# Dividing GpSimd's long instructions, and moving two pieces of its work at the hand-over between two feed-forward layers

### What is the reference?

```python
attn = softmax(where(q_cluster == k_cluster, scale * q @ k.T, -1e9))
x = (attn @ v)                        # [1536, 512]
h = x @ w_in                          # first layer, d_ff 2048
g = where(h >= 1, h, where(h <= -1, 0, (h + 1) ** 2 / 4))
x = g @ w_out1
xn = x / sqrt(mean(x * x) + 1e-6) * rms_g
g = xn @ w_gate                       # second layer, d_ff 1536
out = (g * sigmoid(g) * (xn @ w_val)) @ w_out2
```

### What does the change do?

- GpSimd's low part of a weight pair is made in eight instructions of 224 columns, not four of 448; its high part in four of 448, not one of 1792. The low part of an output weight comes in two instructions of 256 columns, not one of 512; a token sum in two halves of 256 columns, not one of 512. The semaphore counts follow.
- The high part of weight pair 10 is rounded by ScalarE, in one instruction, between its `copy_corner(24)` and `sums_hi(1)`; GpSimd's `high_up(10)` is gone.
- `high_out(10)` and `low_out(10, 0)` stand ahead of `t_sum(5, 0, 1)`, not behind it.

```diff
-        PIECES = 4
+        PIECES = 8
+        HIGH_PIECES = 4
 
         def out_pieces(q):
-            return 2 * q if q < NP1 else 2 * NP1 + q - NP1
+            return 4 * q if q < NP1 else 4 * NP1 + 2 * (q - NP1)
...
                     if j in T_SUM:
-                        act.wait_ge(t_sums, 4 * TURN[prep] + T_SUM[j])
+                        act.wait_ge(t_sums, 8 * TURN[prep] + 2 * T_SUM[j])
...
+            def weights_hi(q):
+                s = q % 3
+                act.wait_ge(up_summed, 4 * q + 4)
+                act.activation(wh[s][:, :, :, :].rearrange("p j k m -> p (j k m)"), wraw[s][:, :, :, :].rearrange("p j k m -> p (j k m)"),
+                               ACT.Copy).then_inc(up_high, HIGH_PIECES)
...
             t_hi(4, 0, 1)
             copy_corner(24)
+            weights_hi(10)
             sums_hi(1)
             silu(24)
...
             def high_up(q):
                 s = q % 3
                 pool.wait_ge(up_summed, 4 * q + 4)
-                pool.tensor_scalar(wh[s][:, :, :, :], wraw[s][:, :, :, :], 1.0, 0.0, ALU.mult, ALU.add).then_inc(up_high, 1)
+                cols = WE // HIGH_PIECES
+                hi, raw = (x[s][:, :, :, :].rearrange("p j k m -> p (j k m)") for x in (wh, wraw))
+                for i in range(HIGH_PIECES):
+                    o = slice(i * cols, (i + 1) * cols)
+                    pool.tensor_scalar(hi[:, o], raw[:, o], 1.0, 0.0, ALU.mult, ALU.add).then_inc(up_high, 1)
 
             def low_up(q, first, count):
                 s = q % 3
                 cols = WE // PIECES
                 hi, lo, raw = (x[s][:, :, :, :].rearrange("p j k m -> p (j k m)") for x in (wh, wl, wraw))
-                pool.wait_ge(up_high, q + 1)
-                for i in range(first, first + count):
+                pool.wait_ge(up_high, HIGH_PIECES * (q + 1))
+                for i in range(2 * first, 2 * (first + count)):
                     o = slice(i * cols, (i + 1) * cols)
                     pool.tensor_tensor(lo[:, o], raw[:, o], hi[:, o].bitcast(F32), ALU.subtract).then_inc(up_split, 1)
...
                 else:
                     i = (q - NP1) % NO2
-                    pool.tensor_tensor(o2l[i][:, :], o2raw[i][:, :], o2h[i][:, :].bitcast(F32), ALU.subtract).then_inc(out_split, 1)
+                    for o in (slice(0, DM // 2), slice(DM // 2, DM)):
+                        pool.tensor_tensor(o2l[i][:, o], o2raw[i][:, o], o2h[i][:, o].bitcast(F32), ALU.subtract)\
+                            .then_inc(out_split, 1)
...
+            def in_halves(out, minuend, subtrahend):
+                for k in range(KH):
+                    pool.tensor_tensor(out[:, k], minuend[:, k], subtrahend[:, k], ALU.subtract).then_inc(t_sums, 1)
...
-                    pool.tensor_tensor(t[:, 1], part(c, 1, 1), part(c, 0, 1), ALU.subtract).then_inc(t_sums, 1)
+                    in_halves(t[:, 1], part(c, 1, 1), part(c, 0, 1))
                 elif k == 1:
-                    pool.tensor_tensor(t[:, 2], part(c, 0, 1), part(c, 0, 0), ALU.subtract).then_inc(t_sums, 1)
+                    in_halves(t[:, 2], part(c, 0, 1), part(c, 0, 0))
                 elif k == 2:
-                    pool.wait_ge(t_sums, 4 * TURN[prep] + 2)
-                    pool.tensor_tensor(t[:, 3], part(c, 1, 1), t[:, 2], ALU.subtract).then_inc(t_sums, 1)
+                    pool.wait_ge(t_sums, 8 * TURN[prep] + 4)
+                    in_halves(t[:, 3], part(c, 1, 1), t[:, 2])
...
             sum_up(10)
-            high_up(10)
             high_out(8)
             t_sum(4, 0, 1)
             t_sum(4, 1, 1)
...
             t_sum(4, 3, 1)
-            t_sum(5, 0, 1)
             high_out(10)
             low_out(10, 0)
+            t_sum(5, 0, 1)
             t_sum(5, 1, 1)
```

More of the change, by code:

```diff
@@ L1276, in first_t @@
                     if j in T_SUM:
-                        act.wait_ge(t_sums, T_SUM[j])
+                        act.wait_ge(t_sums, 2 * T_SUM[j])
                     else:
@@ L2052, in t_lo @@
                     if j in (2, 3):
-                        dve.wait_ge(t_sums, 4 * TURN[prep] + j + 1)
+                        dve.wait_ge(t_sums, 8 * TURN[prep] + 2 * j + 2)
                     dve.tensor_tensor(tl[c][:, j], t_source(c, j), th[c][:, j].bitcast(F32), ALU.subtract).then_inc(t_low, 1)
@@ L2531, in fill_up @@
                 high_up(q)
-                low_up(q, 0, PIECES)
+                low_up(q, 0, PIECES // 2)
             def high_out(q):
@@ L2548, in low_out @@
                     i = q % 2
-                    pool.tensor_tensor(o1l[i][:, e, :], o1raw[i][:, e, :], o1h[i][:, e, :].bitcast(F32), ALU.subtract)\
-                        .then_inc(out_split, 1)
+                    for o in (slice(0, DM // 2), slice(DM // 2, DM)):
+                        pool.tensor_tensor(o1l[i][:, e, o], o1raw[i][:, e, o], o1h[i][:, e, o].bitcast(F32), ALU.subtract)\
+                            .then_inc(out_split, 1)
                 else:
                     i = (q - NP1) % NO2
-                    pool.tensor_tensor(o2l[i][:, :], o2raw[i][:, :], o2h[i][:, :].bitcast(F32), ALU.subtract).then_inc(out_split, 1)
+                    for o in (slice(0, DM // 2), slice(DM // 2, DM)):
+                        pool.tensor_tensor(o2l[i][:, o], o2raw[i][:, o], o2h[i][:, o].bitcast(F32), ALU.subtract)\
+                            .then_inc(out_split, 1)
             def fill_out(q):
@@ L2572, in one_t_sum @@
                         pool.wait_ge(x_scaled, KT * (c + 1))
-                    pool.tensor_tensor(t[:, 1], part(c, 1, 1), part(c, 0, 1), ALU.subtract).then_inc(t_sums, 1)
+                    in_halves(t[:, 1], part(c, 1, 1), part(c, 0, 1))
                 elif k == 1:
-                    pool.tensor_tensor(t[:, 2], part(c, 0, 1), part(c, 0, 0), ALU.subtract).then_inc(t_sums, 1)
+                    in_halves(t[:, 2], part(c, 0, 1), part(c, 0, 0))
                 elif k == 2:
-                    pool.wait_ge(t_sums, 4 * TURN[prep] + 2)
-                    pool.tensor_tensor(t[:, 3], part(c, 1, 1), t[:, 2], ALU.subtract).then_inc(t_sums, 1)
-                else:
-                    pool.wait_ge(t_sums, 4 * TURN[prep] + 3)
-                    pool.tensor_tensor(t[:, 5], part(c, 1, 0), t[:, 3], ALU.subtract).then_inc(t_sums, 1)
+                    pool.wait_ge(t_sums, 8 * TURN[prep] + 4)
+                    in_halves(t[:, 3], part(c, 1, 1), t[:, 2])
+                else:
+                    pool.wait_ge(t_sums, 8 * TURN[prep] + 6)
+                    in_halves(t[:, 5], part(c, 1, 0), t[:, 3])
             def second_t_sum(j, r):
@@ L2607, in early @@
                 if fixed == 3:
-                    low_up(0, 0, PIECES)
+                    low_up(0, 0, PIECES // 2)
                 if fixed == NH - 6:
@@ L2646, in values_and_output @@
                         if fixed == NH - 2:
-                            pool.wait_ge(up_high, 2)
+                            pool.wait_ge(up_high, 2 * HIGH_PIECES)
                         elif fixed is None or fixed + 1 < NH:
@@ L2652, in values_and_output @@
                         else:
-                            pool.wait_ge(out_split, 4)
+                            pool.wait_ge(out_split, 8)
                         pool.wait_ge(output_half_moved[1 - u], filled(n - 1, 1 - u, 1))
```

### What did one profiled run look like?

One profiled execution on the slowest core, in us unless ns is written; L12 is line 12 of the kernel. 1 busy time (PEld: TensorE's weight loads), 2 busy tenths in 40 slices (PEclk: granted clock), 3 DMA queues, 4 the chain that ended last, 5 costly groups with the idle time before them and its releaser, 6 DMA issues.

```text
span 804.5 us, 15368 instructions
## 1 busy us (share of the span) xinstructions
PE 793.7 (99%) x5339; PEld 729.8 (91%) x5339; DVE 640.2 (80%) x1215; ACT 489.1 (61%) x897; POOL 407.5 (51%) x362
## 2 busy tenths in 40 slices
PE   8999999999999999999999999999999999999998
PEld 7999999999988989988999999888999999999997
DVE  7989999989988886666666689997777887878666
ACT  4888888889987876665655678767432222222221
POOL 3143443265578965725444456954494763919000
PEclk9999999999999999999999999999999999999999
DMA  6755475465441102000200200200200202100102
GB/s 159 171 153 135 109 172 127 112 171 122 102 111 46 37 2 79 27 1 27 79 1 27 79 1 28 81 26 2 66 27 2 79 1 64 29 27 27 45 32 83
DMA packets 67491, 53.65 MB, mean 67 GB/s; under 512 B 30432, under 2 KB 55456, under 8 KB 67424
## 3 DMA queue, kind: packets, MB, share of 16 engines
q1 hardware_dynamic: 66320, 52.16, 24.8%
q10 hardware_dynamic: 1104, 0.62, 0.3%
HBM read 27.30 MB, written 3.15 MB: 38 GB/s over the span
## 4 chain that ended last, share of the span: by engine, by line
PE 90%; DVE 4%; ACT 2%; issue 2%; DVEq 0%; ACTq 0%
PE ps L950 34%; PE ps L978 15%; PE ps L992 12%; PE ps L773 8%; PE ps L756 8%; PE ps L723 5%; PE ps L726 4%; PE ps L819 1%; PE ps L820 1%; PE ps L740 1%; DVE gl L2026 1%; PE ps L796 1%; DVE tl L2054 0%; DVE hid L2021 0%; DVE sq L2065 0%
## 5 line engine op out<-in xcount | busy, mean ns | idle before, releaser
L950 PE MATMUL ps<-th,wh 128*128 128x256 f32 x840 | 238.8, 284 | 2.2 <-DVE pair L1957 1.6
L950 PE MATMUL ps<-tl,wh 128*128 128x256 f32 x840 | 237.7, 283 | 0.0
L950 PE MATMUL ps<-th,wl 128*128 128x256 f32 x840 | 237.7, 283 | 0.0
L950 PEld LDWEIGHTS ps<-th,wh 128*128 128x128 f32 x840 | 161.0, 192 | 5.5 <-DVE pair L1957 1.8
L950 PEld LDWEIGHTS ps<-tl,wh 128*128 128x128 f32 x840 | 161.0, 192 | 1.9
L950 PEld LDWEIGHTS ps<-th,wl 128*128 128x128 f32 x840 | 161.0, 192 | 0.0
L2527 POOL TENSOR_TENSOR wl<-wraw,wh 128x448 fp32r<-128x448 f32 x80 | 106.3, 1355 | 1.3
L1816 DVE TENSOR_SCALAR_CACHE_REDUCE sf<-ps 128x768 f32<-128x768 f32 x96 | 91.3, 953 | 13.9 <-PE ps L726 11.7
L1825 DVE TENSOR_TENSOR ptl<-ps,pth 128x512 fp32r<-128x512 f32 x144 | 94.8, 683 | 5.1 <-ACT pth L1199 4.7
L1199 ACT ACTIVATE pth<-ps 128x512 fp32r<-128x512 f32 x144 | 83.0, 591 | 24.2 <-PE ps L773 17.4
L1209 ACT ACTIVATE pbuf<-sf,minn 128x768 f32<-128x768 f32 x96 | 89.1, 930 | 2.7 <-DVE sf L1816 1.4
(11 more groups left out here) (165 smaller groups left out, 1778.6 us busy)
## 6 DMA issues: line engine op xcount, KB each, us to landing
k<-atile SPq DMA_DIRECT2D x30, 192.0 KB, 3.2
q<-atile SPq DMA_DIRECT2D x28, 192.0 KB, 3.4
o1raw<-in_moe_w_out SPq DMA_DIRECT2D x8, 512.0 KB, 3.7
vnat<-in_v SPq DMA_DIRECT2D x16, 192.0 KB, 3.2
wraw<-in_moe_w_in SPq DMA_DIRECT2D x24, 128.0 KB, 2.4
moved<-osb SPq DMA_DIRECT2D x16, 192.0 KB, 3.8
wraw<-in_moe_w_val SPq DMA_DIRECT2D x24, 128.0 KB, 2.7
o2raw<-in_moe_w_out SPq DMA_DIRECT2D x12, 256.0 KB, 3.0
```

What stands on the lines that cost most here:

```text
L950: last = pe.matmul(dst[:, 0:HC], a[w][:, j, kt, :], b[c][:, j, kt, :], start=(opened and kt == 0 and i == 0), stop=(kt == KH - 1 and i == ...
```

### What were the times without the change?

| | before |
|---|---|
| time, median of 3 runs | 807.66 us (807.52 to 808.34) |
| the profiled execution | 806.25 us, span 804.5 us |
| TensorE (PE) busy | 793.7 us, 99% of the span |
| VectorE (DVE) busy | 640.2 us, 80% |
| ScalarE (ACT) busy | 489.1 us, 61% |
| GpSimd (POOL) busy | 407.5 us, 51% |
| TensorE's granted clock | 1.0 over the span |

### What was predicted before the run?

The prediction took TensorE to bound the kernel, idle 10.8 us of a span of 804.5 us. Gains of 1.3 and 0.5 us at the hand-over summed to 1.8 us, giving 805.9 us, within 804.7 to 808.0 us.

### Faster or slower?

Change in run time: +1.1%.

The changed kernel takes 816.12 us (median of 5 runs, 814.04 to 818.0) against 808.19 us for the kernel before (median of 5 runs, 807.52 to 808.34); the ratio estimated from the runs is 1.0111, with a 95% interval of 1.0099 to 1.0123 (the two medians by themselves give 1.0098). The profiled execution took 814.04 us, with a span of 812.2 us.

A forecast was written before the change was run, and what follows sets the result against it.

The forecast's parts named there:

- the hand-over: Stretches of 6 us from 521 and from 542 us, where TensorE idles 1.55 and 1.02 us, 2.57 us to win.
- outside the hand-over GpSimd works with slack: Rest of the kernel: TensorE hardly waits there, so the extra instructions cost and bring next to nothing.
- The sum: Total gain forecast, 1.8 us: 1.3 us from the idle time near 521 us and 0.5 us at 542 us.
- VectorE waits behind a whole GpSimd instruction: VectorE subtractions starting inside a GpSimd instruction: halves cut such a wait by about half, some 0.5 us each.
- ScalarE's copy of pair 10: Ahead of `sumh`: the 1,792-column high part takes ScalarE about 2 us and fits its free gap of 2.88 us.
- the 0.9 us forecast: After ScalarE's copy of pair 10: `sumh` can start about 0.9 us earlier, when ScalarE is free.
- GpSimd was also to wait for this copy: At pair 10: GpSimd waits for ScalarE's high part and leaves VectorE alone for over a microsecond.
- The gain at the hand-over: Near 521 and 542 us: 1.8 us won of TensorE's 2.57 us of idle time.
- the first gap: TensorE's idle 1.55 us in the 6 us from 521 us: VectorE reaches the next step's products some 1.3 us earlier.
- The second: TensorE's idle 1.02 us in the 6 us from 542 us: 0.5 us of it taken as gain.
- The other side: VectorE slows GpSimd, late ScalarE copy delays `sumh`: costs about 1 us, ends at 808.7 us; slower by over 0.2%: 0.08.

### Why was the prediction wrong?

**The main cause.** Dividing the weight pairs' high and low parts on GpSimd made each pair about 1.3 us longer, 21.4 us becoming 24.1 us for two pairs back to back, where GpSimd had only 0.26 us of slack before TensorE needed the second pair. TensorE then waited for a pair's low part three times in the profiled execution, at the hand-over 1.45 us and later 2.22 and 2.38 us. The step behind the first wait ran mostly at the lower clock and took 6.75 us, where a step behind a wait took 5.27 us at full clock. At the hand-over the slack had been 2.9 us; it went as the low part was done 3.8 us later (531.22 us, 527.40 us before), while TensorE no longer idled 1.55 us ahead of it. With only the weight pairs divided the kernel took 816.89 us, 1.1% above the kernel before; with the whole change but the pairs undivided it took 807.47 us, the same as before within 0.13%. With nothing divided and only a copy of 1.2 to 1.4 us added for each pair it took 815.48 us, 1.0% more, so it is GpSimd's time that does it.

**The step that failed: outside the hand-over GpSimd works with slack, so the extra instructions cost next to nothing.** The prediction gave no row for that slack. GpSimd's share of busy time, 51%, and its long idle times look like it, but they stand ahead of a load that can't come earlier, because its buffer is free only once TensorE has done an older pair; from that load on GpSimd worked without a pause until 0.26 us before TensorE's step. The page's 40 slices hide this, and 22.53 us of idle time just ahead of the stretch look like reserve. Two rows would have told it: the end of the low part in the kernel before, 595.76 us, and the start of TensorE's step, 596.02 us. The second place is alike: the last low part of before ends at 743.61 us and TensorE's matmul starts at 743.85 us.

```profile
738.35 5.26 POOL L2527 TENSOR_TENSOR wl<-wraw,wh 128x448 fp32r<-128x448 f32 x4
...
743.85 0.29 PE L950 MATMUL ps<-th,wh 128*128 128x256 f32 x1
```

**A cost left out: an instruction's own.** The sum took no term for added instructions, neither outside the hand-over nor at it. The shortest durations give 163 ns for each added low piece and 180 ns for each added high piece, 1.2 us for a pair. The rows for it stood in the profile of before: the high part's copy took 1.69 us at its shortest for 1,792 columns and the output weight's copy 0.62 us for 512, so 1,280 more columns cost 1.07 us, 0.84 ns each, and 0.19 us belong to no column.

**The mechanism that was right: VectorE waits behind a whole GpSimd instruction.** The prediction said that a subtraction of VectorE that starts inside a GpSimd instruction waits until that one ends, and that halves would shorten this. It did: the longest VectorE subtraction of token operands read from x (the `tl` from `xr`) fell from 1,783 to 1,227 ns, VectorE's busy time from 640.2 to 629.4 us.

```profile
L2054 DVE TENSOR_TENSOR tl<-xr,th x12: 677/684/1783, 283.7 to 559.5; 128x512 fp32r<-128x512 f32 x12
```

```profile
L2062 DVE TENSOR_TENSOR tl<-xr,th x12: 675/804/1227, 285.1 to 562.2; 128x512 fp32r<-128x512 f32 x12
```

The Trainium skill, "SBUF — State Buffer", section "SBUF: two separate sides", calls the port pair that VectorE and GpSimd share "an **exclusive lock**, not a bandwidth split", held for the whole instruction; these rows agree. But VectorE's median there rose from 684 to 804 ns: the waits became shorter and more common.

**ScalarE's copy of pair 10.** Forecast at about 2 us in a gap of 2.88 us; it took 1.69 us. Its end set the start of the `sumh` copy: VectorE's squares were ready at 517.47 us, and `sumh` began only at 518.03 us, as the copy ended. That is 0.76 us earlier than the 518.79 us of before, near the 0.9 us forecast. VectorE's squares and ScalarE's copies after:

```profile
516.71 0.76 DVE L2073 TENSOR_TENSOR sq<-sq 128x512 f32<-128x512 f32 x1
```

```profile
516.43 1.69 ACT L1422 ACTIVATE wh<-wraw 128x1792 fp32r<-128x1792 f32 x1
518.03 0.61 ACT L1429 ACTIVATE sumh<-sq 128x512 fp32r<-128x512 f32 x1
```

GpSimd was also to wait for this copy and leave VectorE alone for over a microsecond. It did not: it worked on without a pause and came to pair 10's low part only at 521.06 us, 2.9 us after the copy's end.

**The gain at the hand-over.** The prediction took 1.8 us out of TensorE's 2.57 us of idle time there, 1.3 us from the first gap and 0.5 us from the second. The first gap did close, all 1.55 us, with the two moves alone and also with only the weight pairs divided, so it cannot be put down to the moves only; with the added copy and nothing else changed it stayed, at 1.63 us. The second grew from 1.02 us to 1.20 us, with the moves alone to 1.33 us (and 0.49 us ahead of it), and with the moves and the halved token sums and output weights to 1.66 us: time won at the first gap was partly waited for again 20 us later, behind VectorE's work on the step. Why that chain did not get shorter was not tried. So in the two kernels without a wait for a weight pair 0.7 and 0.9 us of idle time were won of the 1.8 us, under 0.12% of the time, and the ratios 0.9993 (0.998 to 1.0006) and 1.0002 (0.9991 to 1.0013) don't resolve it.

**The other side.** The prediction's own way to a slower kernel had GpSimd slowed by more and shorter instructions, as it was, but by VectorE coming between them, where 2.4 of the 2.7 us are the added instructions' own cost. It then laid the price on ScalarE's copy and the hand-over, at 1 us, and not on the weight pairs.

**The sum as it was.** Compared step by step, TensorE was already 1.4 us later as the hand-over began. Which part of the change that belongs to, if any, stays open: with the whole change but the pairs undivided TensorE was 2.1 us later at the same matmul, at full clock and in a kernel as fast as before. With the two moves alone it was 2.3 us later, some 1.5 us of it because the clock fell once near 20 us. The rows, for before, after, the pairs undivided and the moves alone:

```profile
497.41 0.17 PE L1001 MATMUL ps<-ones,sumh 128*128 128x2 f32 x1
```

```profile
498.85 0.17 PE L1002 MATMUL ps<-ones,sumh 128*128 128x2 f32 x1
```

```profile
499.52 0.17 PE L1002 MATMUL ps<-ones,sumh 128*128 128x2 f32 x1
```

```profile
499.72 0.17 PE L1001 MATMUL ps<-ones,sumh 128*128 128x2 f32 x1
```

The hand-over added 1.2 us net, the wait near 600 us 2.5 us and the one near 751 us 2.6 us, each with some 0.25 us for a restart (42 matmuls in 5.27 us behind a wait, 5.03 us otherwise). That makes the 7.7 us between the two spans.

### What carries over to other kernels?

An engine's slack is not its idle share: for each thing that a busier engine waits for, take the end of its making and the start of its use, and follow its making back to what starts it; here 51% busy went with 0.26 us of slack. Dividing instructions to let another engine in has a price for each added one, so count it along that chain first, and divide only where the other engine is the one waited for. A wait of TensorE can cost more than its length, since the clock may fall behind it (some 1.5 us more behind several of the waits here).

### What did the runs show of the hardware?

- By the shortest durations, the GpSimd instructions of this kernel have 0.16 to 0.19 us that belong to no column, beside 2.2 ns a column for an fp32 subtraction ((1,133 - 648) / 224) and 0.84 ns for a copy.
- TensorE's clock fell to its lower level behind waits of 1.45, 2.60, 2.21, 2.89, 2.28 and 2.84 us, the first in the changed kernel, the next three with only the pairs divided and the last two with the added copy. Five of the steps behind them took 6.75 or 6.76 us and the one behind 2.60 us 7.70 us, where 5.27 us is a step behind a wait at full clock. In the changed kernel's profiled execution it stayed at 1.00 behind waits of 2.22 and 2.38 us, in the kernel before behind one of 1.55 us, and with the added copy behind one of 1.63 us. With the two moves alone it fell near 20 us (0.60 from 20 to 24 us), where the longest idle time just before was 0.40 us; the kernel before had one of 0.41 us there and kept 1.00. Of the changed kernel's five runs the one of 814.04 us had a mean clock of 0.998, that of 818.0 us one of 0.994. Of the 4.0 us between them that is some 3.3 us (an estimate, 0.004 of 816 us), so how often the clock falls makes most of the scatter. The wait's length alone doesn't decide it; what does is left open.
